# The last output stores of an attention and MLP kernel, divided by partitions between SyncE's and ScalarE's queues

**Profile.** The page is one execution under the profiler, slowest core; times in us unless marked ns, Lnnn a source line. Parts: engine busy times, 40 slices in busy tenths (PEclk is TensorE's granted clock), DMA queues, the critical chain, the costliest instruction groups (busy, mean ns, idle before and its releaser), DMA issues.

```text
span 786.1 us, 14024 instructions
## 1 busy us (share of the span) xinstructions
PE 774.6 (99%) x5553; PEld 747.9 (95%) x5553; DVE 549.9 (70%) x703; ACT 356.2 (45%) x965; POOL 277.9 (35%) x248
## 2 busy tenths in 40 slices
PE   8999999999999999999999999999999999999997
PEld 7899999999999999999999999999999999899996
DVE  4446998999998989889880058656676564854562
ACT  4576785464674455654453567552124110511113
POOL 5457852446942447743362422545000000000000
PEclk9689999999999999999999999999999999999999
DMA  8991510140510245101000222240022000220002
GB/s 166 273 265 48 128 36 31 32 94 8 131 31 2 61 100 119 36 9 52 11 31 2 81 84 83 81 137 1 2 81 81 1 1 20 82 60 2 1 1 80
DMA packets 53256, 49.95 MB, mean 64 GB/s; under 512 B 23520, under 2 KB 44800, under 8 KB 52424
## 3 DMA queue, kind: packets, MB, share of 16 engines
q1 hardware_dynamic: 50756, 48.47, 23.3%
q10 hardware_dynamic: 2436, 0.60, 0.4%
HBM read 37.70 MB, written 11.21 MB: 62 GB/s over the span
## 4 chain that ended last, share of the span: by engine, by line
PE 90%; POOL 3%; DMA 2%; DVE 1%; ACT 1%; issue 1%; SPq 1%; ACTq 0%; POOLq 0%; DVEq 0%
PE PS L786 27%; PE PS L788 26%; PE PS L787 26%; PE PS L1033 2%; PE PS L828 2%; DMA v_tok<-v 1%; DMA out<-late 1%; PE PS L811 1%; POOL G L2203 1%; PE PS L819 1%; POOL vd L2148 1%; PE PS L835 1%; PE PS L980 1%; PE PS L918 1%; PE PS L967 1%
## 5 line engine op out<-in xcount | busy, mean ns | idle before, releaser
L2203 POOL TENSOR_TENSOR G<-g,G 128x288 fp32r<-128x288 f32 x128 | 145.4, 1137 | 219.2 <-ACT G L1303 219.1
L786 PE MATMUL PS<-G,WO 128*128 128x288 f32 x512 | 155.2, 303 | 0.6 <-ACT x2s L1310 0.3
L787 PE MATMUL PS<-G,WO 128*128 128x288 f32 x512 | 151.2, 295 | 0.0
L788 PE MATMUL PS<-G,WO 128*128 128x288 f32 x512 | 150.9, 295 | 0.0
L786 PE MATMUL PS<-XS,WI 128*128 128x288 f32 x480 | 146.1, 304 | 0.0
L787 PE MATMUL PS<-XS,WI 128*128 128x288 f32 x480 | 141.7, 295 | 0.0
L788 PE MATMUL PS<-XS,WI 128*128 128x288 f32 x480 | 141.5, 295 | 0.0
L1298 ACT ACTIVATE PS<-PS 128x288 f32<-128x288 f32 x128 | 50.8, 397 | 129.0 <-PE PS L788 113.4
L786 PEld LDWEIGHTS PS<-G,WO 128*128 128x128 f32 x512 | 96.2, 188 | 3.1 <-issue 1.2
L787 PEld LDWEIGHTS PS<-G,WO 128*128 128x128 f32 x512 | 96.9, 189 | 0.0
L788 PEld LDWEIGHTS PS<-G,WO 128*128 128x128 f32 x512 | 96.7, 189 | 0.0
(11 more groups left out here) (236 smaller groups left out, 1592.1 us busy)
## 6 DMA issues: line engine op xcount, KB each, us to landing
x_scratch<-x2s SPq DMA_DIRECT2D x8, 576.0 KB, 5.5
late<-x_scratch SPq DMA_DIRECT2D x12, 384.0 KB, 3.9
out<-late SPq DMA_DIRECT2D x15, 256.0 KB
qk<-q SPq DMA_DIRECT2D x6, 576.0 KB, 5.5
qk<-k SPq DMA_DIRECT2D x3, 1152.0 KB, 9.4
vb<-v SPq DMA_DIRECT2D x3, 1152.0 KB, 7.6
WOr<-moe_w_out SPq DMA_DIRECT2D x6, 512.0 KB, 7.4
WIr<-moe_w SPq DMA_DIRECT2D x19, 128.0 KB, 2.4
```

The lines of the kernel that those rows point to most:

```text
L786: mm(dst, wt(HI), xt_(HI), start=first, stop=False, skip_group_check=onto)
L787: mm(dst, wt(HI), xt_(LO), start=False, stop=False, skip_group_check=onto)
L788: return mm(dst, wt(LO), xt_(HI), start=False, stop=last, skip_group_check=onto)
L2203: Q.tensor_tensor(G[:, s % NGR, LO], g32[:, s % 2], G[:, s % NGR, HI].bitcast(f32), ALU.subtract).then_inc(g_ready, 1)
```

**Timings so far.**

| | us |
|---|---|
| median of 3 runs | 780.53 |
| lowest, highest | 779.69, 782.52 |
| profiled execution, its own time | 787.87 |
| span of the profiled execution | 786.1 |
| TensorE busy | 774.6 (99%) |
| ScalarE busy | 356.2 (45%) |
| stores of `out` issued by SyncE in the last 15 us | 8 |

**Reference program.**

```python
x = np.ascontiguousarray(attn_out.transpose(0, 2, 1, 3)).reshape(B * S, H * D)   # 2304 x 512
h = x @ w_in                                          # 512 -> 2048
x = (np.maximum(h, 0.0) ** 2) @ w_out                 # 2048 -> 512
h = np.maximum(np.maximum(x @ w1, x @ w2), x @ w3)    # 512 -> 768
out = h @ w_out2                                      # 768 -> 512
```

**Modification.** The last two tiles, as three pieces (tile 16 whole, the left and the right half of tile 17), are each stored as two DMAs. The one of partitions 0 to 63 is issued by SyncE, and the one of partitions 64 to 127 by ScalarE, right after its copy of the piece. The six stores count on a semaphore of their own, and SyncE waits for it at the end. The tiles before these are stored as they were.

```diff
+        last_stored, last_pieces_stored = sem("last_stored"), sem("last_pieces_stored")
+        LAST_PIECES = [(2 * OT * NRD - 2, WHOLE), (2 * OT * NRD - 1, LEFT), (2 * OT * NRD - 1, RIGHT)]
...
-        def out_moves(n, cols=slice(0, DM)):
-            at, end, moves = P * n, P * (n + 1), []
+        def out_moves(n, cols=slice(0, DM), rows=(0, P)):
+            at, end, moves = P * n + rows[0], P * n + rows[1], []
...
-            for n in range(end - OT, end + OT - 1):
+            for n in range(end - OT, end + OT - 2):
                 sp.wait_ge(out_evac, n + 1)
                 for dst, from_ in out_moves(n):
                     sp.dma_start(dst, from_).then_inc(last_stored, 16)
-            for i, cols in enumerate((LEFT, RIGHT)):
-                sp.wait_ge(out_evac, end + OT + i)
-                for dst, from_ in out_moves(end + OT - 1, cols):
-                    sp.dma_start(dst, from_).then_inc(last_stored, 16)
+            for i, (n, cols) in enumerate(LAST_PIECES):
+                sp.wait_ge(out_evac, end + OT - 1 + i)
+                for dst, from_ in out_moves(n, cols, (0, P // 2)):
+                    sp.dma_start(dst, from_).then_inc(last_pieces_stored, 16)
...
+            def store_rest(i):
+                n, cols = LAST_PIECES[i]
+                act.wait_ge(out_evac, 2 * OT * NRD - 1 + i)
+                for dst, from_ in out_moves(n, cols, (P // 2, P)):
+                    act.dma_start(dst, from_).then_inc(last_pieces_stored, 16)
+
             end = 2 * OT * NRD - 1
-            for t in range(OT - 1):
-                read_tile(t, out_place(end - OT + 1 + t), SUM1[NRD - 1][t])
+            read_tile(0, out_place(end - 2), SUM1[NRD - 1][0])
+            read_tile(1, out_place(end - 1), SUM1[NRD - 1][1])
+            store_rest(0)
             read_tile(OT - 1, out_place(end)[:, LEFT], SUM1[NRD - 1][OT - 1])
+            store_rest(1)
             read_tile(OT, out_place(end)[:, RIGHT], RING[NRD - 1][0])
+            store_rest(2)
```

More of the change, by code:

```diff
@@ L432, in attention_and_two_mlps @@
         out_stored = [sem("out_stored0"), sem("out_stored1")]
-        last_stored = sem("last_stored")
+        last_stored, last_pieces_stored = sem("last_stored"), sem("last_pieces_stored")
+        LAST_PIECES = [(2 * OT * NRD - 2, WHOLE), (2 * OT * NRD - 1, LEFT), (2 * OT * NRD - 1, RIGHT)]
         dve_step = sem("dve_step")
@@ L772, in _ @@
                     sp.dma_start(dst, from_).then_inc(last_stored, 16)
-            for i, cols in enumerate((LEFT, RIGHT)):
-                sp.wait_ge(out_evac, end + OT + i)
-                for dst, from_ in out_moves(end + OT - 1, cols):
-                    sp.dma_start(dst, from_).then_inc(last_stored, 16)
+            for i, (n, cols) in enumerate(LAST_PIECES):
+                sp.wait_ge(out_evac, end + OT - 1 + i)
+                for dst, from_ in out_moves(n, cols, (0, P // 2)):
+                    sp.dma_start(dst, from_).then_inc(last_pieces_stored, 16)
             for n in range(2):
                 sp.wait_ge(out_stored[n], stored(end - OT - 2 + n))
-            sp.wait_ge(last_stored, 16 * sum(len(out_moves(n)) * (2 if n == end + 2 else 1) for n in range(end - OT, end + OT)))
+            sp.wait_ge(last_stored, 16 * sum(len(out_moves(n)) for n in range(end - OT, end + OT - 2)))
+            sp.wait_ge(last_pieces_stored, 16 * sum(len(out_moves(n, cols, (0, P // 2))) + len(out_moves(n, cols, (P // 2, P))) for n, cols in LAST_PIECES))
         @block.tensor
```

**Outcome.** About level: a run takes 0.43% more time than it did.

| | before | after |
|---|---|---|
| median, us | 780.32 (6 runs) | 784.05 (6 runs) |
| lowest to highest, us | 779.69 to 782.52 | 783.70 to 784.57 |
| profiled execution: its time, span, us | 787.87, 786.1 | 784.57, 782.8 |
| start of the last copy to the end of the span, us | 786.14 - 780.58 = 5.56 | 782.84 - 774.30 = 8.54 |

The change made the kernel slower: the ratio is 1.0043, with a 95% interval of 1.0031 to 1.0055, so 2.4 to 4.3 us (the quotient of the two medians is 1.0048). The two spans stand the other way round, and must not be compared whole: the traced execution of the kernel before had a lower TensorE clock in its second and third slice, long before the change acts.

The account below looks back on a forecast made before the run. The end was taken as bound by TensorE, then by the 4.1 us drain of output stores; 3.0 us for 64 KB more on four engines, cut to 2.3 us for interleaving, gave 782.8 us, within 779.6 to 784.9.

Parts of the forecast that it names:

- same: Outcome for the whole kernel's time, given a chance of 0.75, against 0.03 for faster and 0.22 for slower.
- TensorE, the copies and the start of the last store stay where they are: Before the final stores: ScalarE's three added issues cost nothing, its 1.05 us idle before the last copy holding one.
- a whole tile's store runs on eight engines: Output stores: eight slowest-moving destination rows use about eight engines at some 22 GB/s each; half tiles share four.
- The sign that this was read from: Stores of tile 13, divided into two of four rows: 0.27 to 0.35 of the engines busy despite the backlog.
- The extra 64 KB take 3.0 us at 22 GB/s: Final stores: four engines carry 128 KB each in place of eight with 64 KB, adding 3.0 us, giving 783.5 us.
- Interleaving of two queues on an engine may give back a part, so I take 2.3 us: Final stores: two queues on one engine may recover part of the 3.0 us, leaving 2.3 us, so 782.8 us.
- The side on which an engine keeps a slow pace of 15 GB/s: Final stores: engines keep the pace of 771 to 775 us, the extra 64 KB cost 4.3 us, giving 784.8 us.
- The side on which ScalarE's halves would find engines of their own: Final stores: 256 KB leave the backlog, saving 1.4 us at 183 GB/s, giving 779.1 us.

**Why the prediction was right, and which term was too small.**

The changed kernel took 784.05 us against 780.32, ratio 1.0043 (1.0031 to 1.0055). The prediction was 782.8 us, in a range of 779.6 to 784.9, with "same" as the likeliest outcome. Direction, mechanism and range held; the size was too small.

The main cause: a store of half a tile (64 partitions, and so four outermost rows in the destination) is worked off by four of the 16 DMA engines, and the halves of a tile, on SyncE's queue and on ScalarE's, get the same four. In the trace of the changed kernel the DMA share falls to 0.27 (4.3 engines) at 95 GB/s behind the last copy, where before it was 0.52 (8.3 engines) at 183 GB/s. The program ended 8.5 us after the start of the last copy in place of 5.6. This stretch is called the drain below. With the same halves on the same two queues, but the destination walked with 16 rows outermost in place of 4, the share rose to 0.86 at 259 GB/s, the drain took 3.7 us, and the kernel took 779.32 us (the rows of the last two tiles come out in another order there).

Point by point:

- "TensorE, the copies and the start of the last store stay where they are": right. The last copy waits 1.05 us for TensorE in both traces. Of ScalarE's three additional issues, of 0.55 to 0.66 us, two lie in its idle time, and the third comes behind the last copy.
- That a whole tile's store runs on eight engines, as many as its destination has outermost rows, and half a tile's on the same four, whichever queue it is on: right. The share of 0.27 after bears it out; in five us of it ScalarE's queue took 12.7% of the 16 engines and SyncE's 11.6%, together four engines. With all halves on SyncE's queue alone the share was 0.25 to 0.28 as well. With the pieces left whole and shared out between the two queues it stayed at 0.5, and the time was that of the kernel before (ratio 1.0002, 0.9993 to 1.0011). The Trainium skill says the same in "DMA: Bandwidth & Descriptors", section "Why a DMA increments its semaphore by 16 and not by 1": a DMA takes the largest number of engines up to 16 that divides the slowest dimension of both its access patterns, and on SyncE's and ScalarE's queues the lowest-numbered ones. By that rule 4 and 64 give four engines, 8 and 128 eight, 16 and 64 sixteen; the traces agree with 0.27, 0.52 and up to 0.86 of 16. Which engines they were by number is in no trace here.
- The sign that this was read from, a share of 0.27 to 0.35 around the one tile that is stored as two half stores, was in part luck. The windows of the prediction mix three states. Cut finer, the trace before has:

```profile
771.00:772.60 1.60, 1.60 (x9) 1.33 (x8) 0.22 (x1) 1.44 (x3) 0.00 (x0) 1.00 0.00 0
772.60:775.10 2.50, 2.50 (x13) 2.07 (x12) 0.00 (x0) 0.38 (x2) 0.00 (x0) 1.00 0.45 111
775.10:776.60 1.50, 1.50 (x8) 1.24 (x7) 0.00 (x0) 0.49 (x1) 0.00 (x0) 1.00 0.26 79
776.60:778.00 1.40, 1.40 (x10) 1.23 (x9) 0.00 (x0) 0.28 (x1) 0.00 (x0) 1.00 0.44 50
```

The last two columns are the share and GB/s. The 0.27 averages 1.6 us in which nothing moved with a stretch near a half. Only the 1.5 us from 775.1 to 776.6 show the quarter that the prediction had in mind, and they do fit four engines.

- "The extra 64 KB take 3.0 us at 22 GB/s": right as far as single traces tell. The drain grew by 8.54 - 5.56 = 3.0 us with two queues, and by 2.4 us (to 7.9) with all halves on one; an engine moved 22 GB/s before and after where the drain was steady.
- "Interleaving of two queues on an engine may give back a part, so I take 2.3 us": the term that made the sum too small. No trace shows anything given back: four engines moved 94 to 98 GB/s with two queues, after two slower us of 84 and 66, and 90 to 97 with one. Without this discount the sum would have been 783.5 us. The medians alone would favour two queues, 784.05 us against 786.04 with all halves on one, but the traced drains do not show where those 2 us went.
- The side on which an engine keeps a slow pace of 15 GB/s (784.8 us): the measured 784.05 us lies nearer to it than to the forecast, but the trace does not bear it out. Where the drain was steady an engine moved 22 GB/s; only two us were slower, at 17 to 19 GB/s for each engine.
- The median rose by 3.7 us, 0.7 more than the drain in the two traces. Both lie within the interval of 2.4 to 4.3 us. The kernel before, traced a second time, ended 4.24 us after the start of the last copy instead of 5.56, because its earlier stores drained faster, so 3.0 us may be the low end of the difference. How often each drain occurs was not measured.
- The side on which ScalarE's halves would find engines of their own (779.1 us) did not come: the two halves together kept some four engines busy, not eight.

What stays open: with all halves on SyncE's queue the kernel took 786.04 us, 2 us more than with two queues, though its traced drain was no longer (7.9 us). With only the last tile divided, the drain grew by some 0.9 us where 1.5 were worked out; the drain of one and the same kernel differs by 1.3 us between two executions, so this neither confirms nor refutes that size.

**What to carry to other kernels.**

Before dividing a store or a load, look at the outermost dimension that each half has on either side: here going from 8 outer rows to 4 took half of the eight DMA engines away, and a second queue did not bring others. The sign to look for in a profile is a DMA share that rests at a plain fraction of 16 (a half, a quarter) while stores are waiting; what brought engines back in the runs was a destination with more outer rows, not another queue: eight by leaving the pieces whole (780.64 us), or 16 by another order of the walk (779.32 us). The second left the rows of the last two tiles in another order; a kernel with 16 outer rows and every row in its place was not tried.

**What the runs showed of the hardware beyond the forecast.**

In the three us before it stores the last two tiles, the kernel before moved 68 GB/s in one execution and 85 GB/s in another, at nearly the same share of busy engines (0.35 and 0.39), and the program ended 5.56 or 4.24 us after the start of its last copy. The slower pace was also seen in the changed kernel, with all halves on one queue and with the last tile alone divided (68 to 69 GB/s), the faster one with whole pieces on two queues and with 16 rows outermost (94 and 87 GB/s), each time before the first store that differs. What sets it was not tried.

With 16 rows outermost, the stores moved 259 GB/s at a share of 0.86 in the 1.5 us around the last copy, which is 19 GB/s for each busy engine, and 254 GB/s at 0.73 in the next us, which is 22, as with four or eight engines. Whether sixteen busy engines would hold 22 GB/s each for longer is not shown.

The pace of one engine was not constant. In the kernel before, the stores ran at 50 GB/s with a share of 0.44 from 776.6 to 778.0 us, 7 GB/s for each busy engine, and at 22 in the drain a few us later. A high share alone so does not mean a high rate. What slowed them was not tried.
